# Two slab loads asked for behind the first gather, and the split of the third slab moved within each block

## The edit

The sync engine asks for slabs three and four of the first block when both halves of the first gather have landed, in place of when the last rows were sent. In every block ScalarE fills slab three behind the fourth feature (`f == 3`) in place of the first. VectorE splits the two halves of slab three behind the fifth and the seventh feature in place of the second and the fourth.

```diff
             send_rows(NT - 1)
-            sp.wait_ge(row_sent[(NT - 1) % 4], 16 * NT // 4)
+            for r in range(2):
+                sp.wait_ge(slots_landed[r], 16)
             for j in (2, 3):
                 sp.dma_start(stage[:, j, :], slabs[j * P:(j + 1) * P, :]).then_inc(slab_landed[j], 16)
...
                     hidden_part(f)
                     if f:
                         hidden_hi(f - 1)
-                    if f == 0:
+                    if f == 3:
                         fill(2)
...
                     hidden_sum(f)
                     if f:
                         hidden_lo(f - 1)
-                    if f in (1, 3):
-                        half = slice(f // 2 * SLAB // 2, (f // 2 + 1) * SLAB // 2)
+                    if f in (4, 6):
+                        half = slice((f - 4) // 2 * SLAB // 2, (f - 2) // 2 * SLAB // 2)
                         dve.wait_ge(hi_done, RING * i + 1)
                         done = nc.vector.tensor_tensor(w_lo[:, 2, half], stage[:, 2, half],
                                                        w_hi[:, 2, half].bitcast(F32), ALU.subtract)
-                        if f == 3:
+                        if f == 6:
                             done.then_inc(split_done, 1)
```

## What the kernel has to compute

```python
x = attention(q, k, v)                  # 1536 tokens x 512
logits = x @ w_gate                     # 8 experts
e = argmax(logits, axis=1)              # a token's expert; the first `capacity` tokens of each are kept
h = np.maximum(disp[e] @ w1[e], 0.0)    # 512 -> 1024
y = gate_w * (h @ w2[e])                # 1024 -> 512
h = np.maximum(y @ w_in, 0.0)           # 512 -> 2048
out = h * h @ w_out                     # 2048 -> 512
```

## Baseline

| what | value |
|---|---|
| time before, median of 3 runs | 524.64 us (523.78 to 525.21) |
| the profiled execution's own time | 523.89 us |
| its span | 522.1 us |
| TensorE busy | 499.2 us (96%) |
| VectorE busy | 281.1 us (54%) |
| ScalarE busy | 267.1 us (51%) |
| TensorE's longest wait (for the first gather) | 6.5 us |
| mean granted TensorE clock | 0.988 of full speed |

### One profiled run, no edit

The page is one execution under the profiler, slowest core; times in us unless marked ns, Lnnn a source line. Parts: engine busy times, 40 slices in busy tenths (PEclk is TensorE's granted clock), DMA queues, the critical chain, the costliest instruction groups (busy, mean ns, idle before and its releaser), DMA issues.

```text
span 522.1 us, 8938 instructions
## 1 busy us (share of the span) xinstructions
PE 499.2 (96%) x3149; PEld 436.3 (84%) x3149; DVE 281.1 (54%) x519; ACT 267.1 (51%) x426; POOL 134.7 (26%) x123
## 2 busy tenths in 40 slices
PE   6999976999999999999999999999999999999993
PEld 5888855999999999999788888888888888888882
DVE  3677873887788688778562333444333236332111
ACT  3546662857757767677553444354443337433210
POOL 1433520010010110680142221352212235122212
PEclk9999997999999999999999999999999999999998
DMA  8999535576575674785652222225223223100002
GB/s 279 288 302 343 147 128 192 213 283 231 200 281 182 260 278 160 224 241 167 221 215 97 91 82 80 106 74 222 80 80 136 87 99 111 50 0 0 0 0 80
DMA packets 20709, 82.36 MB, mean 158 GB/s; under 512 B 6609, under 2 KB 6865, under 8 KB 13521
## 3 DMA queue, kind: packets, MB, share of 16 engines
q1 hardware_dynamic: 17392, 72.63, 40.5%
q0 software_dynamic: 3008, 7.36, 3.7%
q10 hardware_dynamic: 288, 2.10, 1.1%
HBM read 75.72 MB, written 6.36 MB: 157 GB/s over the span
## 4 chain that ended last, share of the span: by engine, by line
PE 87%; DMA 4%; issue 3%; DVE 2%; ACT 1%; POOL 1%; SPq 1%; DVEq 0%; POOLq 0%; ACTq 0%
PE ps L315 49%; PE ps L335 18%; PE ps L337 9%; PE ps L1002 2%; PE ps L993 2%; PE ps L1101 2%; PE ps L985 1%; DMA slot_rows<-x_all,row_block 1%; DMA cap_i<-capacity 1%; PE ps L1029 1%; DMA x_all<-x_rows 1%; PE ps L1012 1%; PE ps L1023 1%; ACT w_hi L539 1%; POOL out L496 1%
## 5 line engine op out<-in xcount | busy, mean ns | idle before, releaser
L315 PE MATMUL ps<-w_hi,h_split 128*128 128x512 f32 x384 | 125.1, 389 | 0.0
L707 DVE TENSOR_TENSOR w_lo<-stage,w_hi 128x2048 fp32r<-128x2048 f32 x46 | 104.6, 2289 | 33.2 <-ACT w_hi L539 33.2
L315 PE MATMUL ps<-x_split,w_hi 128*128 128x512 f32 x384 | 118.3, 389 | 0.7 <-DVE x_split L928 0.7
L491 POOL TENSOR_TENSOR square<-relu 128x512 f32<-128x512 f32 x48 | 64.1, 1336 | 190.4 <-ACT relu L674 190.0
L539 ACT ACTIVATE w_hi<-stage 128x2048 fp32r<-128x2048 f32 x54 | 102.2, 1907 | 11.8 <-PE ps L315 11.8
L942 DVE TENSOR_TENSOR h_split<-square,h_split 128x512 fp32r<-128x512 f32 x48 | 33.2, 693 | 134.7 <-POOL square L491 134.7
L674 ACT ACTIVATE relu<-ps 128x512 f32<-128x512 f32 x48 | 28.6, 597 | 130.3 <-PE ps L315 130.3
L315 PEld LDWEIGHTS ps<-x_split,w_hi 128*128 128x128 f32 x384 | 72.0, 188 | 15.8 <-DVE x_split L928 1.0
L315 PEld LDWEIGHTS ps<-w_hi,h_split 128*128 128x128 f32 x384 | 72.0, 188 | 14.9
L335 PE MATMUL ps<-h_split,w_hi 128*128 128x440 f32 x256 | 80.3, 373 | 0.5 <-DVE w_lo L707 0.5
L335 PE MATMUL ps<-x_split,w_hi 128*128 128x440 f32 x256 | 79.9, 373 | 0.5 <-DVE x_split L834 0.4
(11 more groups left out here) (130 smaller groups left out, 520.2 us busy)
## 6 DMA issues: line engine op xcount, KB each, us to landing
stage<-slabs SPq DMA_DIRECT2D x54, 1024.0 KB, 4.9
y_sorted<-tiles_in SPq DMA_DIRECT2D x21, 512.0 KB, 8.8
x_all<-x_rows SPq DMA_DIRECT2D x12, 256.0 KB, 7.5
stage<-slabs ACTq DMA_DIRECT2D x2, 1024.0 KB, 11.5
y_sorted<-tiles_in SPq DMA_DIRECT2D x4, 256.0 KB, 6.0
cst<-consts SPq DMA_DIRECT2D x1, 549.0 KB, 6.5
slot_rows<-x_all,row_block POOLq DMA_INDIRECT x16, 5.2
row_next<-slot_token SPq DMA_DIRECT2D x14, 0.5 KB, 2.5
```

The lines of the kernel that those rows point to most:

```text
L315: done = nc.tensor.matmul(out_ap, w[a], x[b], start=first and n == 0, stop=last and n == 2)
L491: nc.gpsimd.tensor_tensor(square[:, f % 2, :], relu[:, f % 2, :], relu[:, f % 2, :], ALU.mult).then_inc(f_square, 1)
L707: nc.vector.tensor_tensor(w_lo[:, j, :], stage[:, j, :], w_hi[:, j, :].bitcast(F32), ALU.subtract).then_inc(split_done, 1)
```

## Timing with the edit

Change in run time: +4.6%.

With the change the kernel took 549.91 us in the median of four runs (544.48 to 550.32), against 524.69 us before: a ratio of 1.0459 with a 95% interval of 1.0392 to 1.0525. It is slower by 25 us. The profiled execution took 550.07 us.

What follows compares the result with a forecast made beforehand. The prediction took TensorE to bound the kernel where the change acts, running without a gap inside a block. Its sum was 524.6 - 2.5 + 17.6 = 539.7 us, with a range of 534.5 to 543.5 us.

Steps and rivals of the forecast that it cites:

- The gather: Before the first block: asking for the slabs behind the first gather brings that block forward by about 2.5 us.
- The wait: In each of eight blocks: the first down product waits 2.2 us for VectorE's second half of slab three.
- Eight blocks cost 17.6 us: Over all eight blocks: 2.2 us of idle TensorE in each adds 17.6 us to the kernel.
- nothing behind it gives this back: Behind the idle time before the down products: TensorE has no other gap to shorten, so the 2.2 us stay lost.

## Review

### Why the prediction was wrong in size

The forecast was 539.7 us, slower, and the kernel took 549.9 us.

**The gather: right.** The prediction gave about 2.5 us for a first gather that no longer shares the DMA queues with 2 MB of slabs. With the load's place changed alone the kernel took 521.7 us against 524.8 us, a gain of 3.1 us by the medians and of 2.3 us by the ratio (0.9957, interval 0.9938 to 0.9976). In the whole change little of it is left to see: with the blocks' order changed alone the kernel was 0.4 us slower than with both. The halves of the first gather landed in 3.3 to 3.7 us in place of 6.6 to 7.4 us. What they share is the 16 DMA engines and not a queue: while the first gather was under way in the kernel before, one queue carried 2.10 MB and took 71% of the engines' time, another carried 0.52 MB and took 18%; with the slabs asked for later only the second carried anything. The Trainium skill's page "DMA: Bandwidth & Descriptors", section "Queues, rings and completion order", says that each DMA engine takes turns between the queues that have work for it. The trace agrees as far as a gather lands twice as fast when the slabs' queue is empty; the turns themselves are in no trace here.

**The wait: right.** The prediction let VectorE begin the second half of slab three after the sixth and seventh feature, so that the down products wait 2.2 us in each of eight blocks. The trace shows a wait of 2.0 us at the same place, and a block whose clock held grew from 20.52 to 22.78 us, by 2.26 us. Eight times that is 18.1 us (17.6 forecast), and it is the larger part of the loss.

**The step that failed: "Eight blocks cost 17.6 us", as if TensorE resumed at the speed at which it had stopped.** Behind six of the eight waits the granted clock fell from 1.00 to 0.50, that is from 2.4 to 1.2 GHz, and such a block took 24.43 us, 1.65 us more than one without a fall. The span of the traced execution grew by 26.1 us where the forecast has 15.1, so 11.0 us were missing. Five of the six falls lie between the first down products of blocks 1 and 8 and cost 5 x 1.65 = 8.3 us of that. Another 1.7 us are in block 1: its up products began earlier and met the fall around the wait for the gather, so they ran at half clock for 5.7 us (83.2 to 88.9) against 1.2 us before. The sixth fall, behind block 8's wait, left only 0.5 us: with useless products in the waits and no fall the same stretch took 10.75 us, against 11.49 us before and 11.99 us with the fall. So the forecast's "nothing behind it gives this back" was also off, by 0.7 us at the end of the expert stage. The decisive run is the one with these added products: VectorE's half was done as late as before, the clock stayed at 1.00 behind all eight waits, every block took 22.8 us, and the kernel took 538.6 us, almost the forecast. The Trainium skill's page "TensorE: Matmul & The Clock Gate", section "HAM oscillation — how this bites in real kernels", describes a loop that loses its clock anew in every pass because each pass waits, with waits longer than these. The trace agrees, in six passes of eight, and shows it for waits of 2.0 us. The price was visible before the run: the kernel before has one fall, from 80 to 86.7 us, around its wait for the first gather. The prediction did not ask whether a shorter wait would bring another.

**The main cause** of the 25 us is thus the order within the blocks. Moved alone, fill and split took the kernel to 550.3 us, as slow as the whole change. TensorE waits for the low part of slab three in every block, 8 x 2.26 = 18.1 us, and six times loses its clock behind the wait, 1.65 us each where a whole block shows it. With the fill back in its old place and the split left late, the wait halved to 1.07 us, no fall came, and the kernel took 532.0 us: the late split costs by itself, and the late fill on top lengthens the wait and brings the falls.

**What stays open.** Why the clock held behind the waits of blocks 4 and 7, whose waits of 2.0 us are like the others, and why one of the four timed runs of the change took 544.5 us where the others took about 550 us: its mean granted clock was 0.98 where theirs was 0.97, which would fit fewer falls, but no trace shows their number.

### What to carry to other kernels

When work on a helper engine is put later in its order, place its new end against the first instruction that needs it, step by step through both helper engines: that gave 2.2 us here, and 2.26 us were measured. Then price the wait at the speed that follows it: where the bounding engine is TensorE, look in the profile at what its clock did around any wait that is already there, since a gap that comes back in every pass can cost again in slower products: here 1.65 us behind six of eight waits, on top of 2.26 us for each wait. Test two moves that travel in one change apart; here one of them gained 2 to 3 us and the other lost 25.

### What the runs showed of the hardware that was not expected

- TensorE's clock fell after it had resumed. In the first block it resumed at 97.98 us at 1.00, and the clock was at 0.50 from about 99.2 to 102.6 us, while TensorE was busy without a gap. In the stretches of 1 us of the kernel after (busy time of PE, PEld, DVE, ACT and POOL, then the granted clock, the DMA share and GB/s) the wait itself, 97 to 98 us, still shows 1.00:

```profile
97.00:98.00 1.00, 0.02 (x1) 0.02 (x1) 1.00 (x2) 0.00 (x0) 0.00 (x0) 1.00 0.06 25
98.00:99.00 1.00, 1.00 (x6) 0.96 (x7) 0.84 (x3) 0.74 (x2) 0.00 (x0) 1.00 0.00 0
99.00:100.00 1.00, 1.00 (x6) 0.92 (x5) 0.07 (x1) 1.00 (x1) 0.00 (x0) 0.59 0.78 131
100.00:101.00 1.00, 1.00 (x5) 0.93 (x4) 0.51 (x1) 1.00 (x2) 0.00 (x0) 0.50 0.93 393
...
102.00:103.00 1.00, 1.00 (x6) 0.94 (x6) 1.00 (x2) 0.25 (x1) 0.00 (x0) 0.71 0.24 98
```

- Waits of 2.0 us were followed by a fall six times in eight (five in eight with the blocks' order changed alone), waits of 1.07 us in none of eight. Added products with no use, in the place of the longer waits, made the kernel 11 us faster.
